# Inside a fused recurrence, mixing and attention kernel: the turned X and the turned state move from a transposing group of their own into the group that solves X

**Trace summary.** The page is one execution under the profiler, slowest core; times in us unless marked ns, Lnnn a source line. Parts: engine busy times, 40 slices in busy tenths (PEclk is TensorE's granted clock), DMA queues, the critical chain, the costliest instruction groups (busy, mean ns, idle before and its releaser), DMA issues. The chain is left out here.

```text
span 1101.2 us, 51473 instructions
## 1 busy us (share of the span) xinstructions
PE 1005.2 (91%) x23136; PEld 729.8 (66%) x23136; DVE 580.9 (53%) x1288; ACT 435.7 (40%) x1219; POOL 323.8 (29%) x564
## 2 busy tenths in 40 slices
PE   4888877999999998999999898999999898999987
PEld 3666665667666786666766687666666787555566
DVE  6877862444346887234345787333335775210274
ACT  3766753322223565322223555422123554310165
POOL 4555553333333533123332444122322420000000
PEclk9999998999999999999999999899999998999989
DMA  7233332134122322112211231111110111000000
GB/s 241 73 109 94 110 102 80 39 94 126 48 68 61 94 62 73 32 45 65 67 42 50 86 99 54 58 41 48 41 48 24 50 57 41 21 1 1 1 13 25
DMA packets 47994, 68.38 MB, mean 62 GB/s; under 512 B 19744, under 2 KB 34848, under 8 KB 47776
## 3 DMA queue, kind: packets, MB, share of 16 engines
q1 hardware_dynamic: 47776, 65.09, 19.8%
HBM read 57.19 MB, written 7.86 MB: 59 GB/s over the span
## 5 line engine op out<-in xcount | busy, mean ns | idle before, releaser
L571 POOL TENSOR_TENSOR QI<-R,consts 128x256 f32<-128x256 f32 x180 | 135.0, 763 | 329.5 <-DVE R L793 309.5
L793 DVE COPY R<-PB 128x512 f32<-128x512 f32 (+1 forms) x147 | 95.4, 654 | 71.6 <-PE PB L1067 60.5
L666 ACT COPY R<-PB 128x512 f32<-128x512 f32 (+1 forms) x111 | 65.1, 586 | 151.8 <-PE PB L1067 145.2
L1354 PE MATMUL PB<-uf,W 128*128 128x384 f32 x320 | 112.4, 497 | 0.7 <-issue 0.7
L1386 PE MATMUL PB<-work,W 128*128 128x384 f32 x320 | 109.5, 493 | 0.0
L1059 PE MATMUL PB<-R 64*64 64x64 f32 x4032 | 85.0, 224 | 11.5 <-DVE UP L852 5.1
L1059 PEld LDWEIGHTS PB<-R 64*64 64x64 f32 x4032 | 70.7, 136 | 34.9 <-issue 22.2
L1354 PEld LDWEIGHTS PB<-uf,W 128*128 128x128 f32 x320 | 58.0, 189 | 46.3 <-issue 12.2
L1386 PEld LDWEIGHTS PB<-work,W 128*128 128x128 f32 x320 | 58.9, 190 | 37.5
L982 DVE TENSOR_SCALAR work<-PB 128x384 f32<-128x384 f32 x40 | 22.3, 558 | 115.5 <-PE PB L1361 60.2
L760 ACT COPY work<-PB 128x512 f32<-128x512 f32 (+3 forms) x128 | 53.4, 446 | 57.8 <-PE PB L1451 57.6
(11 more groups left out here) (155 smaller groups left out, 2073.1 us busy)
## 6 DMA issues: line engine op xcount, KB each, us to landing
EA<-ea_dram SPq DMA_DIRECT2D x48, 498.0 KB, 3.5
LA<-la_dram SPq DMA_DIRECT2D x48, 384.0 KB, 3.4
VT<-vt_dram SPq DMA_DIRECT2D x48, 80.0 KB, 3.0
x_mid_dram<-XO SPq DMA_DIRECT2D x192, 20.0 KB, 1.9
xs<-x_mid_dram SPq DMA_DIRECT2D x24, 160.0 KB, 3.4
out_dram<-work SPq DMA_DIRECT2D x24, 160.0 KB, 1.8
W<-w_dram SPq DMA_DIRECT2D x7, 320.0 KB, 4.4
W<-w_dram SPq DMA_DIRECT2D x1, 1280.0 KB, 8.4
```

Of the source, the lines that this page charges most:

```text
L571: nc.gpsimd.tensor_tensor(QI[j][:].rearrange("p (u g t) -> p u g t", u=2, g=2), src.rearrange("p u (g t) -> p u g t", g=2), eye3.unsqueeze ...
L666: freed(nc.scalar.copy(tile[:, 8 * C:8 * C + hi], ps[:, 1, 0:hi]), group, i)
L793: freed(nc.vector.tensor_copy(tile[:, lo:hi], PB[PLACE[group, i][0]][:, 0, lo:hi]), group, i)
L1354: mm = nc.tensor.matmul(b_[:, j, 0:HW], W1[:, f, lo:lo + P], uf[:, f, j * HW:(j + 1) * HW], start=(f == 0 and m % 2 == 0), stop=(f == 1 an ...
```

**Old kernel.**

| | before |
|---|---|
| median of 3 runs | 1105.41 us (1104.24 to 1112.44) |
| the profiled execution: time, span | 1102.97 us, 1101.2 us |
| PE busy (share of the span) | 1005.2 us (91%) |
| PEld busy | 729.8 us (66%) |
| DVE busy | 580.9 us (53%) |
| ACT busy | 435.7 us (40%) |
| POOL busy | 323.8 us (29%) |
| granted TensorE clock, mean | 0.977 |
| PE busy in 60 to 160 us | 81.89 of 100 us |
| PE busy in 260 to 860 us | 574.79 of 600 us |

**Reference program.**

```python
# r,k,v,w,a,b: (batch 4, heads 8, seq 768, head_dim 40)
for t in range(S):
    y[:, :, t] = np.einsum('bhd,bhde->bhe', rt, state)
    Sa = np.einsum('bhde,bhe->bhd', state, at)
    state_decay = state * wt[:, :, None, :] - np.einsum('bhd,bhe->bhde', Sa, bt)
    state = state_decay + np.einsum('bhd,bhe->bhde', vt, kt)
# x = y as (4, 768, 320)
# mixing:     u = x + (x^T U V)^T ; u + relu(u w_ch1) w_ch2      (rank 32, hidden 1280)
# attention:  4 experts of head size 64, the best 2 of 4 per token by a gate, causal softmax(q k^T / 8) v wo
```

**Modification.** C3 is gone from all three lists of groups. Its member o1 joins B2, the group that solves X. The turned X is no longer a transpose of XS: it is a second product, of US as weights with the inverse R47. The turned state is eight products of 40-row blocks of the state with a 40x40 identity, in place of two 128x128 transposes. ScalarE's copies XF and SS follow that of XS in B2's drain, and VectorE's XO, where it shares the group, waits for all three. SS has another order of heads, and the reader of it is changed to match.

```diff
-          "B1": ("r2", "r5"), "B2": ("X", "o3"), "B3": ("s2", "s1"), "B4": (),
-          "C1": ("r3", "r6"), "C2": ("s3", "ST"), "C3": ("o1",), "C4": (), "T42": ("t4",), "T31": (), "A4": (), "B5": ()}
-LAST = {**BESIDE, "C2": ("s3",), "C4": ("ST",), "A3": ("U",), "A4": ("o2",), "B2": ("X",), "B5": ("o3",)}
+          "B1": ("r2", "r5"), "B2": ("X", "o1", "o3"), "B3": ("s2", "s1"), "B4": (),
+          "C1": ("r3", "r6"), "C2": ("s3", "ST"), "C4": (), "T42": ("t4",), "T31": (), "A4": (), "B5": ()}
+LAST = {**BESIDE, "C2": ("s3",), "C4": ("ST",), "A3": ("U",), "A4": ("o2",), "B2": ("X", "o1"), "B5": ("o3",)}
...
-PERIOD = ("A1", "A2", "mix", "A3", "B1", "mix", "scan", "den", "B3", "B2", "mix", "C1", "C2", "mix", "C3", "inv", "bk")
-LAST_PERIOD = ("A3", "A1", "A2", "T42", "B2", "B3", "scan", "den", "C3", "B1", "inv", "A4", "C1", "B5", "C2", "bk", "C4")
-FIRST_PERIOD = ("B3", "A3", "scan", "B4", "den", "A1", "B1", "C2", "T42", "inv", "B2", "A2", "bk", "C4", "C3", "C1", "A4", "T31", "B5")
+PERIOD = ("A1", "A2", "mix", "A3", "B1", "mix", "scan", "den", "B3", "B2", "mix", "C1", "C2", "mix", "inv", "bk")
+LAST_PERIOD = ("A3", "A1", "A2", "T42", "B2", "B3", "scan", "den", "B1", "inv", "A4", "C1", "B5", "C2", "bk", "C4")
+FIRST_PERIOD = ("B3", "A3", "scan", "B4", "den", "A1", "B1", "C2", "T42", "inv", "B2", "A2", "bk", "C4", "C1", "A4", "T31", "B5")
...
@@ ScalarE, B2
                     freed(nc.scalar.copy(XS[:].rearrange("p (g u c) -> p u g c", g=2, u=2)[:, :, :, 0:D],
                                          ps[:, :, 0:2 * D].rearrange("p u (g d) -> p u g d", g=2)), "B2", n)
+                    freed(nc.scalar.copy(XF[:].rearrange("p (g q t) -> p q g t", g=2, q=2),
+                                         ps[:, :, 4 * C:6 * C].rearrange("p q (g t) -> p q g t", g=2)), "B2", n)
+                    freed(nc.scalar.copy(SS[:].rearrange("p (g q d) -> p q g d", g=2, q=2),
+                                         ps[:, :, 6 * C:6 * C + 2 * D].rearrange("p q (g d) -> p q g d", g=2)), "B2", n)
...
-                elif what == "C3":
-                    is_full(act, "C3", n)
-                    ps = PB[PLACE["C3", n][0]]
-                    freed(nc.scalar.copy(XF[:], ps[:, 0, 0:4 * C]), "C3", n)
-                    freed(nc.scalar.copy(SS[:].rearrange("p (x d) -> p x d", d=D), heads(ps[:, 1, 0:4 * C])), "C3", n)
...
@@ VectorE, B2
-                        partly_out(dve, 1, what, n)
+                        partly_out(dve, 3, what, n)
...
@@ TensorE
             def features(n, out):
-                taken(pe, "X", n)
-                for g in range(2):
-                    nc.tensor.transpose(out[:, 1, g * P:(g + 1) * P], at(ST, n)[:, g * P:(g + 1) * P], ident)
-                for g in range(2):
-                    mm = nc.tensor.transpose(out[:, 0, g * P:(g + 1) * P], XS[:, g * P:(g + 1) * P], ident)
+                for g, p, u in HEADS:
+                    lo, x = u * 8 * C + 6 * C + g * C, 2 * u + g
+                    nc.tensor.matmul(out[feat(u), p, 4 * C + g * C:4 * C + g * C + C],
+                                     US[half(p ^ u), x * D:x * D + D], R47[half(p ^ u), lo:lo + C], start=True, stop=True)
+                for g, p, u in HEADS:
+                    x, col = 2 * g + p, 6 * C + g * D
+                    mm = nc.tensor.matmul(out[feat(p), p ^ u, col:col + D], at(ST, n)[feat(u), x * C:x * C + D],
+                                          eye[feat(u), 0:D], start=True, stop=True)
                 return mm
...
-                                     SS[feat(p), packed(g, u)], start=(g == 0), stop=False, skip_group_check=True)
+                                     SS[feat(p), packed(g, p ^ u)], start=(g == 0), stop=False, skip_group_check=True)
...
@@ TensorE, the order within B2
-                        mm = solved(chunk_of("X", n), out_)
+                        solved(chunk_of("X", n), out_)
+                        mm = features(chunk_of("o1", n), out_)
...
-                elif what == "C3":
-                    mm = features(chunk_of("o1", n), out_)
-                    filled(mm, *step)
```

**Estimate beforehand.** TensorE was taken to bound the kernel beside the recurrence, chains through the drains counting too in the first batch. 1105.4 - 3 (half of 6 us) - 2 (handshakes) gave about 1101 us, 1089 to 1113 eight times in ten.

**Effect.** The kernel now needs 2.8% more time.

| | before | changed |
|---|---|---|
| median | 1104.83 us (4 runs, 1101.96 to 1112.44) | 1136.08 us (4 runs, 1134.32 to 1143.11) |
| ratio | | 1.0284, 95% interval 1.0216 to 1.0352 |
| span of the profiled execution | 1101.2 us | 1133.2 us |
| PE busy | 1005.2 us | 1019.7 us |
| PE idle before matmuls, ended by "issue" | 26.4 us in 32 waits | 46.0 us in 52 waits |

The kernel is 2.8% slower; the forecast was 1101 us. The last rows are sums over all rows of the same views, and over the clock records, of the two traces.

What follows compares the result with a forecast made beforehand.

Steps and rivals of the forecast that it cites:

- TensorE's own queue: Wherever the recurrence runs beside other work, TensorE is the bound: busy 574.79 of the 600 us from 260 to 860.
- The sum: Per chunk, two eight-head products replace four transposes: about 43.6 against 39.0 us busy in all, so nothing won by busy time.
- The bubble of one group fewer: In TensorE's queue, dropping the transposing group saves its hand-over bubble: 0.12 us per chunk, about 6 us, half taken back.
- The strongest way to the other side: Filler gone, B2's slot held longer: 36 later chunks wait 0.6 us more, 22 us, ending at 1121; slower by over 1%: 0.17.

**Why the prediction was wrong.**

**What bounds the kernel.** Forecast: TensorE's own queue. That held: TensorE's waits that other engines ended came to 64.5 us before and 62.5 us after, and the loss is time in which TensorE stands still though no semaphore explains it, or runs slowly. But the queue was priced by what its instructions take once they are there.

**The step that failed: 28 more matmul instructions per chunk for nothing.** The sum set two products of eight heads, 32 matmuls, against four transposes and found them equal: by busy time 43.6 against 39.0 us, by the steps in the queue 0.46 against 0.58 us. As execution that was right, even generous: the products measured 37.5 us busy and 0.20 and 0.17 us a step. Left out, as a cost put at nothing, was that TensorE's instructions come in blocks of 16 KB, which hold about 126 matmuls with their weight loads. At 0.23 us for 16 matmuls a block lasts 126 x 0.23 / 16 = 1.8 us where small products follow one another. A transpose takes (0.58 - 0.17) / 4 = 0.1 us for one matmul and gives the next block time; a matmul of a small product takes 0.23 / 16 us = 14.4 ns. Where a block ran out among dense products, TensorE stood for up to 2.06 us in the middle of a product with no semaphore in it:

```profile
PE PB L1224 <- issue: 6.5, 4, 1.9
PE PB L1046 <- issue: 6.4, 8, 1.8
...
PE PB L1066 <- issue: 4.7, 5, 1.7
...
PE PB L1058 <- issue: 4.6, 6, 1.5
```

These are waits of the changed kernel's PE in us, how often and the longest. All such waits together went from 26.4 to 46.0 us, +19.6 us, which is more than the whole rise of PE's idle time (96.0 to 113.5 us).

**The main cause.** The small products' added instructions, through the stalls where a block runs out and the slower clock behind them, and not the group that they stand in. The span of the changed kernel is 32.0 us longer: TensorE's waits that no semaphore explains are 19.6 us more, those that other engines ended 2.0 us less, and PE busy is 14.5 us more. With the products put into the old group, nothing merged, the kernel took 1132.07 us, a ratio of 1.0306 for the 1.0284 of the change, with 13.1 us more of such waits and 20.5 us more at the half clock. So the products alone make the loss. With all the old work kept, its transposes too, and 14 matmuls of constants per chunk added, such waits rose by 10.4 us, and the kernel took 1136.45 us against 1107.44. Not all of these 29.0 us are delivery: the small products ahead of the transposes made the group 0.87 us long for 0.53 us, about 16 us in 48 chunks with no stall in it. That the waits are the delivery of blocks is read from the traces: stalls in the middle of products, 126 matmuls or a multiple apart, each ending about 2.4 us after a 16 KB instruction packet started.

**What the stalls set off.** PE busy rose by 14.5 us though the work had the same price. In the first batch of the changed kernel five stretches ran at the half clock, 1.2 GHz; four began within 1.3 us of the end of such a stall. One, in the timeline of PE, and the stretches behind it (PE busy and its matmuls first, granted clock third from the end):

```profile
79.89 0.55 PE L1075 MATMUL PB<-R,QI 64*64 64x128 f32 x10 [1.59 <-issue]
```

```profile
80.90:91.10 10.20, 9.49 (x206) 7.83 (x198) 5.17 (x12) 5.20 (x14) 2.85 (x5) 0.50 0.28 75
91.10:101.30 10.20, 9.21 (x374) 7.65 (x370) 8.74 (x23) 6.85 (x22) 5.46 (x9) 1.00 0.35 115
```

At a granted clock of 0.50 the recurrence got through 206 matmuls in 10.2 us, at 1.00 through 374 in the next 10.2 us. Time at the half clock went from 51.2 to 85.3 us, +34.1 us, which can cost at most half of that, 17 us. The Trainium skill, "TensorE: Matmul & The Clock Gate", Part 1, says that the half rate is the default and activity releases it, with no level between; the trace agrees, 0.50 and 1.00 only. What it costs is seen in the kernel that leaves every ninth place beside the attention empty. Its first batch has the same 5026 matmuls and the same 18.9 us of waits that no semaphore explains; with 30.7 us at the half clock for 41.0 it took 194.1 us for 199.2. That the stalls caused the drops is argued from their order in time alone: two stalls of 1.35 and 1.74 us in the first batch had no drop right behind them, and some drops elsewhere stand behind ordinary waits. The kernel with only the product of X lost 3.0% with just 54.6 us at the half clock.

**The bubble of one group fewer, 6 us won.** In TensorE's queue it was there: beside the mixing the four transposes took 0.53 us from their start to the next group's (median), the two products in the new place 0.38 us. In the time it was not seen. With and without the merger the ratios are 1.0284 and 1.0306, with intervals that overlap. The merger took 9.1 us out of the mixing stages and put 16.8 us into the attention stages, by the two profiles. Part of the latter may be pacing: four groups to each unit of attention, with one group fewer per chunk, put the recurrence into the first ten units and left the last one or two bare. With every ninth place left empty the stages fell from 313.3 to 306.6 us and the kernel to a ratio of 1.0223, whose interval still overlaps. The terms of the forecast add up to 1100.4 us, which it gave as about 1101; nothing hangs on that.

**The strongest way to the other side.** Forecast was 1121 us through waits for UP once the transposes no longer filled TensorE behind C2. The direction was right, the mechanism wrong. Waits for UP, the output of an elementwise step on VectorE, fell. The kernel before, then the changed one:

```profile
PE PB L1059 <- DVE UP L852: 5.1, 6, 1.2
...
PE PB L1094 <- DVE UP L852: 3.0, 5, 1.2
```

```profile
PE PB L1093 <- DVE UP L851: 2.0, 3, 1.2
...
PE PB L1058 <- DVE UP L851: 0.9, 1, 0.9
```

They were 10.9 us in all before and 3.2 us after.

**What stays open.** The loss is not a price per instruction. In the old group, nothing merged, products in place of the state's transposes alone (1.0300), in place of those of X alone (1.0303) and in place of both (1.0306) cost the same, though they add 14, 14 and 28 matmuls per chunk. Part of that has a cause that the traces show: where small products stand ahead of 128x128 transposes, the group takes 0.66 or 0.73 us where two products take 0.40 us, 0.26 to 0.33 us per chunk or up to 12 and 16 us in all. But the waits that no semaphore explains did not rise with the number either: 42.7, 40.7 and 39.5 us, from 26.4. Where the borders fall is the likely other part. The kernel before with 64 matmuls put once at its start took 1.0136 times as long, of which up to 6.4 us, 0.6%, was their own time; the remaining 8.7 us (1.6 to 15.7) at unchanged work suggests that its borders lay well. Borders and number were not separated further, and no run varied the other transfers, so whether they slow the delivery is not known.

**What to carry to other kernels.**

Where an engine runs a stream of very short instructions, count instructions as well as busy time: 16 matmuls of 14 ns are not the same as two transposes of 0.1 us, although both take 0.2 us. Read idle time "<- issue" inside a run of one line first, and count the instructions between such gaps; a fixed distance tells of the delivery of instructions. A kernel that is tuned to within a per cent may owe some of it to where its blocks of instructions end, so an edit that only adds a few instructions can lose more than it touches. Look also at what stands next to an instruction that is added: seven small products ahead of four transposes took 0.34 us where their own issue was priced at 0.20 us.

**What was not expected of the hardware.**

A block of 16 KB held about 126 matmuls with their weight loads, and the stalls ended about 2.4 us after its packet started (median of 46 in the changed kernel, 2.48 us for 27 in the kernel before). Dense small products use a block up in 1.8 us, so delivery can bound TensorE: in the attention stage of batch 0 the changed kernel's blocks came 3.4 to 4.5 us apart for ten units, many of them 3.7 us. 14 matmuls per chunk that nobody reads cost 2.7% of this kernel, 29.0 us: three times the 9.7 us of their issue, and still nearly twice the 16 us that they took in the queue.

A change of kind costs too. Two 128x128 transposes gave way to two more after 0.21 us, to small products after 0.32 to 0.37 us; a small product of eight heads gave way to transposes after 0.37 us, to another product after 0.2 us.
